# Expert layers of a fused attention and mixture-of-experts kernel: w1 blocks stationary, 256 tokens moving, routing once a pair

**Profile.** How to read it: one execution, slowest core, us unless ns; L and a number is a source line. 1 busy time by engine, 2 the same in 40 slices (tenths; PEclk the granted TensorE clock), 3 DMA queues, 4 the chain that set the end, 5 groups by cost and what they waited for, 6 DMA issues and landing times.

```text
span 1581.8 us, 27887 instructions
## 1 busy us (share of the span) xinstructions
PE 1516.5 (96%) x9414; PEld 1325.5 (84%) x9415; DVE 846.4 (54%) x2117; ACT 616.5 (39%) x977; POOL 208.4 (13%) x165
## 2 busy tenths in 40 slices
PE   7999999999994999999999999978999999999996
PEld 7999999999993888888888888866888888888885
DVE  5677777777752646555566646444235345243321
ACT  4445445545541424434344424323234244243321
POOL 0001101100135101101111101012011111011100
PEclk9999999999995999999999999998999999999998
DMA  3323324323324222230333132212313334113110
GB/s 99 103 76 119 121 75 132 97 78 85 106 94 153 107 74 82 95 145 32 147 141 130 54 147 76 100 45 77 153 45 141 146 126 168 47 35 145 47 43 26
DMA packets 79418, 154.60 MB, mean 98 GB/s; under 512 B 40348, under 2 KB 44444, under 8 KB 71200
## 3 DMA queue, kind: packets, MB, share of 16 engines
q1 hardware_dynamic: 60064, 62.03, 13.6%
q10 hardware_dynamic: 8208, 59.00, 9.3%
q0 software_dynamic: 11120, 33.24, 5.4%
HBM read 121.01 MB, written 37.24 MB: 100 GB/s over the span
## 4 chain that ended last, share of the span: by engine, by line
PE 95%; DVE 2%; DMA 1%; issue 1%; POOL 0%; SPq 0%; ACT 0%; DVEq 0%; POOLq 0%; ACTq 0%
PE ps L1026 10%; PE ps L1126 10%; PE ps L1108 9%; PE ps L1110 9%; PE ps L1109 9%; PE ps L1128 9%; PE ps L1127 9%; PE ps L996 7%; PE ps L1116 4%; PE ps L968 3%; PE ps L1083 2%; PE ps L969 2%; PE ps L970 2%; PE ps L1095 2%; PE ps L982 2%; PE ps L1089 1%
## 5 line engine op out<-in xcount | busy, mean ns | idle before, releaser
L589 ACT ACTIVATE h_sb<-ps 128x512 f32<-128x512 f32 x160 | 95.7, 598 | 509.2 <-PE ps L1110 509.2
L1126 PE MATMUL ps<-w_hi,hT_hi 128*128 128x512 f32 x640 | 263.6, 412 | 0.0
L1108 PE MATMUL ps<-w_hi,xT_hi 128*128 128x512 f32 x640 | 259.2, 405 | 3.0 <-DVE xT_lo L887 3.0
L1110 PE MATMUL ps<-w_hi,xT_lo 128*128 128x512 f32 x640 | 252.4, 394 | 0.0
L1109 PE MATMUL ps<-w_lo,xT_hi 128*128 128x512 f32 x640 | 251.3, 393 | 0.0
L1128 PE MATMUL ps<-w_hi,hT_lo 128*128 128x512 f32 x640 | 250.0, 391 | 0.0
L1127 PE MATMUL ps<-w_lo,hT_hi 128*128 128x512 f32 x640 | 249.4, 390 | 0.0
L894 DVE TENSOR_TENSOR hT_lo<-ps,hT_hi 128x512 fp32r<-128x512 f32 x160 | 110.4, 690 | 250.7 <-ACT hT_hi L594 250.7
L1026 PE MATMUL ps<-kv_sb,q_feat 128*128 128x81 f32 (+1 forms) x1280 | 157.5, 276 | 0.8 <-DVE kv_sb L692 0.3
L1026 PEld LDWEIGHTS ps<-kv_sb,q_feat 128*128 128x128 f32 (+1 forms) x1280 | 144.0, 184 | 12.4 <-issue 3.1
L775 DVE TENSOR_TENSOR w_lo<-raw,w_hi x60 | 137.6, 2293 | 31.3 <-ACT w_hi L499 19.6
(11 more groups left out here) (150 smaller groups left out, 2287.9 us busy)
## 6 DMA issues: line engine op xcount, KB each, us to landing
raw<-w ACTq DMA_DIRECT2D x56, 1024.0 KB, 8.3
xs<-routed SPq DMA_DIRECT2D x82, 264.0 KB, 2.7
qk<-qk_in SPq DMA_DIRECT2D x64, 320.0 KB, 4.0
vv<-v_in SPq DMA_DIRECT2D x32, 256.0 KB, 3.3
raw<-w SPq DMA_DIRECT2D x8, 1024.0 KB, 6.0
v_last<-v_last_in SPq DMA_DIRECT2D x32, 64.0 KB, 2.8
routed<-ys_out,pos_i POOLq DMA_INDIRECT x41, 4.2
out<-ys,id_i POOLq DMA_INDIRECT x41, 3.9
```

Of the source, the lines that this page charges most:

```text
L589: a.activation(h_sb[:, half * BANK:(half + 1) * BANK], ps_H[half], ACT.Relu).then_inc(s_Hsb[l], 1)
L1108: t_.matmul(ps_H[half], xT_hi[:, k, :], hi[:, k, cols], start=(k == 0), stop=False)
L1110: last = t_.matmul(ps_H[half], xT_lo[:, k, :], hi[:, k, cols], start=False, stop=(k == KT - 1))
L1126: t_.matmul(ps_Y, hT_hi[:, f, :], hi[:, f, :], start=(f == 0), stop=False)
```

**Starting point.**

| what | value |
| --- | --- |
| time, median of 3 (lowest to highest) | 1581.32 us (1579.66 to 1583.49) |
| the profiled execution: time, span | 1583.56 us, 1581.8 us |
| PE, DVE, ACT, POOL busy | 96%, 54%, 39%, 13% |
| chain that ended last | PE 95%, DVE 2%, DMA 1% |
| first expert matmul of layer 1, last expert matmul of layer 2 | at 504.6 us, at about 1568 us |
| PE records in 600 to 1080 us (layer 1) | 2489, busy 463.71 of 480 us |
| PE records in 1110 to 1540 us (layer 2) | 2104, busy 430.00 of 430 us |
| PE waits for the transfer of xs (two, where the layers begin) | 28.9 us, the longest 17.7 us |
| tiles in each layer (160 evictions of half an h, two layers) | 40 |
| conversions of w_hi, layer 1: 7 us windows in which one expert's first begins | 514, 598, 647, 731, 787, 829, 885, 955 us |
| the same, layer 2 (the last expert has none) | 1081, 1165, 1207, 1263, 1305, 1403, 1452 us |

**Reference program.**

```python
def _moe2_ref(x, w_gate, w1, w2):            # the second layer; the first has a sigmoid gate as well
    logits = x @ w_gate
    expert_idx = np.argmax(logits, axis=1)
    ...
    for e in range(E):
        mask = expert_idx == e
        xe = x[mask]
        h = np.maximum(xe @ w1[e], 0.0)
        ye = h @ w2[e]
        out[mask] = gate_w[mask, None] * ye
```

**Patch.** A unit is now a pair of tiles, 256 tokens (w = 2), or the odd last tile of an expert (w = 1); an expert has at least one pair. In the first product a block of w1 (128x128) is stationary and the 256 (or 128) tokens of x move, so that h comes out transposed: ReLU and the hi part are one ScalarE instruction from PSUM, ReLU and the lo part one VectorE instruction. The transposes and the buffer of h are gone. The second product is as before, once for each tile. Routing for the second layer is done once a unit, always for two tiles. The lo part of the weights is written over the raw weights, in two such buffers instead of one raw and two lo; the pieces of the next expert are issued by SyncE, in the queue of the xs loads, when the expert before the current one is done with its weights, and all four are split in the first pair of an expert. During attention 16 DMAs more preset rows of the two tables.

```diff
             if wait:
                 eng.wait_ge(s_plan[l], 1)
             with eng.Fori(0, E // 2) as pair:
                 for par in range(2):
-                    n = eng.value_load(plan[l][0:1, bass.ds(pair * 2 + par, 1)], min_val=1, max_val=CAP // P)
-                    s0 = eng.value_load(plan[l][0:1, bass.ds(pair * 2 + (par + E), 1)], min_val=0, max_val=CAP // P + E)
+                    n = eng.value_load(plan[l][0:1, bass.ds(pair * 2 + par, 1)], min_val=1, max_val=CAP // (2 * P))
+                    u0 = eng.value_load(plan[l][0:1, bass.ds(pair * 2 + (par + E), 1)], min_val=0, max_val=UNITS)
+                    odd = eng.value_load(plan[l][0:1, bass.ds(pair * 2 + (par + 3 * E), 1)], min_val=0, max_val=1)
                     if start is not None:
-                        start(par, pair, s0)
+                        start(par, pair, u0)
                     with eng.Fori(0, n) as j:
-                        body(par, pair, s0 + j, j)
-                    if end is not None:
-                        end(par, pair, n)
-
...
+                for e in range(E):
+                    sp.dma_start(routed[l][e * CAP + P:e * CAP + 2 * P, :], nobody_row[:, :]).then_inc(s_pre[l], 16)
+                load_pairs(pairs_loaded, pairs_loaded + 1)
+                pairs_loaded += 1
             for c in range(PIECES):
                 load_pairs(pairs_loaded, pairs_loaded + 2)
                 pairs_loaded += 2
-                load_piece(sp, c, 0)
+                load_piece(sp, c, 0, 0)
             load_pairs(pairs_loaded, HEADS // 4)
+            sp.wait_ge(s_lgsb, B)
+            sp.wait_ge(s_xold, B)
             for c in range(PIECES):
-                sp.wait_ge(s_wlo, c + 1)
-                load_piece(sp, c, 1)
+                load_piece(sp, c, 1, 1)
             for l in range(2):
                 sp.wait_ge(s_plan[l], 1)
...
+                def load_rows(w, par, pair, u, j, u0, l=l):
+                    sp.wait_ge(s_xsfree[l], u + 1)
+                    row = (pair * 2 + par) * CAP + j * (2 * P)
+                    if w == 2:
+                        sp.dma_start(xs[:, :, :], routed[l][bass.ds(row, 2 * P), :].rearrange("(t p) d -> p t d", p=P)).then_inc(s_xs[l], 16)
+                    else:
+                        sp.dma_start(xs[:, 0, :], routed[l][bass.ds(row, P), :]).then_inc(s_xs[l], 16)
+                    if w == 2:
+                        with sp.If(j < 1):
+                            refill(par, pair, u0, l)
+                def refill(par, pair, u0, l):
+                    g = pair * 2 + (l * E + par)
+                    guard = ExitStack()
+                    if par == 0:
+                        guard.enter_context(sp.If(pair > 0))
+                    elif l == 1:
+                        guard.enter_context(sp.If(pair < E // 2 - 1))
+                    with guard:
+                        nxt = nc.s_assert_within(
+                            g + 1, 0, 2 * E - 1, skip_runtime_bounds_check_because="the branch bounds it")
+                        wait_alone(sp, s_wlo, g * PIECES + PIECES // 2)
+                        wait_alone(sp, s_H[l], u0 * 4)
+                        for c in range(PIECES // 2):
+                            load_piece(sp, c, nxt, 1 - par)
+                        wait_alone(sp, s_wlo, g * PIECES + PIECES)
+                        wait_alone(sp, s_Y[l], u0 * 2)
+                        for c in range(PIECES // 2, PIECES):
+                            load_piece(sp, c, nxt, 1 - par)
                 expert_loops(sp, l, load_rows, start=other_fills, wait=False)
...
+            def send_next(w, par, pair, u, j, u0):
+                wait_alone(pool, s_ysout, u + 1)
+                wait_alone(pool, s_pos2, u + 1)
+                for t in range(2):
+                    scatter(routed[1], last_row, pos_i[:, t:t + 1], ys_out[:, t, :], s_sent2)
...
+                def unit(w, par, pair, u, j, u0, l=l):
+                    hT_hi_part(u, 0, w)
                     if l == 0:
+                        yT_copy(u, 0)
+                    hT_hi_part(u, 1, w)
                     if l == 0:
+                        yT_copy(u, 1)
+                    split_next(w, l, par, pair, j, 0)
+                    hT_hi_part(u, 2, w)
+                    if l == 0:
+                        send_copy(u)
+                    split_next(w, l, par, pair, j, 1)
+                    hT_hi_part(u, 3, w)
+                    if l == 0:
+                        route_exp(u)
...
+                link(v_.tensor_scalar(tiles_f[:, :], cnt_i[:, :], 2.0, None, ALU.max))
+                link(v_.tensor_copy(tiles_i[:, :], tiles_f[:, :]))
+                v_.tensor_scalar(plan[l][:, 0:E], tiles_i[:, :], 1, None, ALU.arith_shift_right)
+                link(v_.tensor_scalar(plan[l][:, 3 * E:4 * E], tiles_i[:, :], 1, None, ALU.bitwise_and))
+                link(v_.tensor_tensor(units_f[:, :], plan[l][:, 0:E], plan[l][:, 3 * E:4 * E], ALU.add))
+                link(v_.tensor_tensor_scan(ends_f[:, :], ones_e[:, :], units_f[:, :], 0.0, ALU.mult, ALU.add))
...
+                def xT_lo_part(u, t, l=l):
+                    dve.wait_ge(s_Thi[l], u * 2 + (t + 1))
+                    cols = slice(t * P, (t + 1) * P)
+                    v_.tensor_tensor(xT_lo[:, :, cols], ps_T.rearrange("p (k t) -> p k t", t=P), xT_hi[:, :, cols],
+                                     ALU.subtract).then_inc(s_Tlo[l], 1)
+                def hT_lo_part(u, q, w, l=l):
+                    dve.wait_ge(s_HThi[l], u * 4 + (q + 1))
+                    v_.scalar_tensor_tensor(hT_lo[:, 2 * q:2 * q + 2, 0:w * P], h_block(q, w), 0.0,
+                                            hT_hi[:, 2 * q:2 * q + 2, 0:w * P], ALU.max, ALU.subtract).then_inc(s_HTlo[l], 1)
+                def evict(u, t, w, l=l):
+                    if t == 0:
+                        dve.wait_ge(s_xsfree[l], u + 2)
+                        if l == 0:
+                            dve.wait_ge(s_ysout, u + 1)
+                        else:
+                            dve.wait_ge(s_out, u * 32 + 32)
+                        v_.tensor_copy(ys[:, 0:w, ID], meta[:, 0:w, 0])
+                        if w == 1:
+                            v_.memset(ys[:, 1, ID:ID + 1], NOBODY)
+                        if l == 1:
+                            v_.tensor_copy(id_i[:, 0:w], meta[:, 0:w, 0])
+                            if w == 1:
+                                v_.memset(id_i[:, 1:2], int(NOBODY))
+                    dve.wait_ge(s_Y[l], u * 2 + (t + 1))
+                    if t < w:
+                        v_.tensor_scalar(ys[:, t, 0:DM], ps_Y[t], meta[:, t, 1:2], None, ALU.mult).then_inc(s_ys[l], 1)
+                    else:
+                        v_.memset(away[:, 2:3], 0.0).then_inc(s_ys[l], 1)
...
+                def unit(w, par, pair, u, j, u0, l=l):
+                    hT_lo_part(u, 0, w)
+                    hT_lo_part(u, 1, w)
+                    split_next(w, l, par, pair, j, 0)
+                    hT_lo_part(u, 2, w)
                     if l == 0:
+                        take_logits(u)
+                        choose_next(u)
+                    split_next(w, l, par, pair, j, 1)
+                    hT_lo_part(u, 3, w)
+                    split_next(w, l, par, pair, j, 2)
+                    xT_lo_part(u + 1, 0)
                     if l == 0:
+                        route_b_next(u)
+                    evict(u, 0, w)
+                    xT_lo_part(u + 1, 1)
+                    split_next(w, l, par, pair, j, 3)
+                    evict(u, 1, w)
+                    dve.wait_ge(s_ys[l], u * 2 + 4)
+                    take_meta(u + 1)
...
+                def first_product(u, q, w, par, l=l):
                     hi, lo = w1_of(w_hi[par]), w1_of(w_lo[par])
+                    if q == 0:
+                        pe.wait_ge(s_Tlo[l], u * 2 + 2)
+                    elif q == 3:
+                        pe.wait_ge(s_HTlo[l], u * 4 + 1)
+                    for f in (2 * q, 2 * q + 1):
+                        o = h_block(q, w)[:, f % 2, :]
+                        cols = slice(f * P, (f + 1) * P)
+                        for k in range(KT):
+                            t_.matmul(o, hi[:, k, cols], xT_hi[:, k, 0:w * P], start=(k == 0), stop=False)
+                            t_.matmul(o, lo[:, k, cols], xT_hi[:, k, 0:w * P], start=False, stop=False)
+                            last = t_.matmul(o, hi[:, k, cols], xT_lo[:, k, 0:w * P], start=False, stop=(k == KT - 1))
+                    last.then_inc(s_H[l], 1)
...
+                def second_product(u, t, w, par, fs, l=l):
                     hi, lo = w2_of(w_hi[par]), w2_of(w_lo[par])
+                    rows = slice(t * P, (t + 1) * P)
+                    if fs[0] == 0:
+                        pe.wait_ge(s_ys[l], u * 2 + (t + 1))
                     for f in fs:
...
+                def unit(w, par, pair, u, j, u0, l=l):
+                    first_product(u, 0, w, par)
```

(92 more changed lines are left out.)

320 lines of the change are left out of this document (123 added, 197 removed).

**Effect.** New time over old: 1.0232, so slower.

| | time (median, range) | against the kernel before |
| --- | --- | --- |
| before | 1580.82 us (1579.66 to 1583.49) | |
| after | 1617.33 us (1615.84 to 1620.76) | ratio 1.0232 (95% interval 1.021 to 1.0253) |

The change makes the kernel 36.5 us slower. The page of the kernel after begins like this. Its costliest group is one of the three matmul lines of the first product. (PE is TensorE, PEld its loads of stationary data, DVE VectorE, ACT ScalarE, POOL GpSimd, SP SyncE; a q behind the name is the engine's queue.)

The account below looks back on a forecast made before the run. The prediction took PE to bound the kernel in the expert layers. Pairs -45, odd tiles +40, xs +20, layer starts +10 and seam +6 sum to +31 us on 1581: 1612 us, range 1582 to 1650.

Parts of the forecast that it names:

- Pairs: First product of two tiles: 11.5 us instead of 11.0, but 1.8 us of transposes go; about 37 pairs, -45 us.
- Odd tiles: Odd last tiles of experts: still 96 matmuls, 9.6 us against 5.5; about +5.7 us each, seven give +40 us.
- a wait of 1.3: End of an odd unit: the next unit waits for a ScalarE copy (0.6 us) and a VectorE subtraction (0.7).
- xs behind the weight pieces inside the layers: Expert starts: two pieces and a double xs land some 16 us later, PE wants xs after 14 or 17; +20 us.
- Starts of the layers and the seam: Layer starts: four pieces ahead of the first xs, +10 us together; routing two tiles and two scatters at the seam, +6.
- the collision with the pieces: Where a layer starts, four weight pieces (24 us) go ahead of the first xs in its queue: +10 us together.
- Routing once a pair: Routing for the second layer, done once a pair: leaves PE's work as it was, no term in the sum.

Follow-up runs that it names:

- the last variant: Changed kernel with odd units with x stationary, weight pieces early at the seam and late at the start, first row transposes in two PSUM banks: 1554.10 us (0.9837).

**Why the prediction was right, and which of its steps failed.**

The forecast was 1612 us (1582 to 1650) and slower; 1617 was measured. The main cause is the odd last tile of an expert. Its first product still takes 96 matmuls, now with 128 columns each. Half the columns of a pair brought the time of one only from 0.12 to 0.11 us, so the product takes 10.7 us where the 24 matmuls of 512 columns took 5.4. With the odd tiles computed the old way inside the new kernel, the time fell by 47.6 us (1612.2 to 1564.6 us), more than the change lost in all. 23.7 us of it are the four odd tiles of layer 2. In layer 1, 5.9 us are waits of PE on its own issue that went with them, and about 3 us more (an estimate) the half clock behind those waits.

- **Pairs: forecast -45 us, about right.** The step said that a pair saves four blocks of transposes and pays 0.5 us in shorter matmuls, 1.2 us net. Two tiles took 24.54 us and a pair takes 23.38, so 37 pairs give -43 us. With the odd tiles computed the old way, layer 2 with its 18 pairs is 19.0 us shorter than before the change, 1.06 us for each pair. With all odd tiles left out of both kernels the changed one is 24 us faster (1476.3 against 1500.4 us). Some 20 us of that are waits for weights (13.3 us) and half clock behind them (about 7, an estimate) that only the kernel before with its shortened experts has, so this pair of runs confirms the direction only. What is left, some 4 us, is small because the changed form still pays for the seam and the starts and has 9.4 us of waits on its own issue.
- **Odd tiles: forecast +40 us for seven, at 5.7 each. The mechanism was right, the size too small.** The terms that the forecast names (9.6 against 5.5 us of matmuls, 0.9 less and 0.45 more for transposes, a wait of 1.3) add up to 5.0 and not 5.7. There are six odd tiles: 37 pairs and seven would be 81 tiles, and the two layers have 80. In layer 2 one takes 18.7 us against 12.3, +6.4; four make +26. In layer 1 one takes 24.7 against 13.7, +11; two make +22. Of the 6.4 us, 5.2 are the narrow matmuls, which take 0.11 us each and not the 0.10 of the forecast. The sum, +48, has two parts that the forecast did not have. An odd unit of layer 1 is routed for two tiles, about 1.4 us (an estimate, from 13.7 less 12.3). And behind the 128-column matmuls and the small matmuls of the routing, PE ran at 1.2 GHz for 7 us in each odd unit of layer 1. When the odd units moved 256 columns instead, the clock stayed at 2.4 GHz and layer 1 got 4 us shorter with more work in it. The wait of 1.4 us behind each odd unit was forecast (1.3) and is there: when the transposes were placed earlier, six such waits went, 8.5 us, and the kernel took 1614.2 us, 3 us less.
- **xs behind the weight pieces inside the layers: forecast +20 us, measured 0. This is the step that failed.** It took the 6.0 us from issue to landing of a 1 MB piece as the time that each of several pieces adds. That is a latency. Issued one behind the other, four pieces moved at about 400 GB/s (401 inside layer 2, 390 to 413 at the seam), about 2.6 us each. In one such place of layer 2 the load of xs behind them landed 6.6 us before PE wanted it, and PE never waited for xs inside a layer.
- **Starts of the layers and the seam: forecast +16 us (10 + 6), measured about +21** (seam +16.9, first product of layer 1 3.9 us later). For the time between the layers, the seam, the collision with the pieces was rightly seen, but in part for the wrong reason. At the seam the pieces also stretched scatters that GpSimd issues in another queue, from 2.7 to 8.3 us; so the order in one queue is not all of it, and what is in flight in one queue slows another. Issued 11 us earlier, right behind the last product of layer 1, the same pieces left the seam 9.0 us shorter (and the kernel took 1612.2 us, 5 us less). The rest is the chain for two tiles: a second block of row transposes with its copy and subtraction (2.6 us at each start), and a second block of output transposes and a second scatter (2.5 us at the seam). The 3.9 us at the start of layer 1 understate it: in the profiled execution of the kernel before, attention ended 5.6 us later, behind a fall of the clock. In a form of the changed kernel whose attention ended as late (479.1 us) the first product came 33.7 us behind it, against 24.9 before. Like for like the start costs about 9 us and both together about 26.
- **Not forecast:** two waits of PE on its own issue in layer 1, 5.9 us together, near the entries into the second and the third expert; the first was followed by 6 us at half clock. They are in every form of the changed kernel (with the odd units left out there are three, 9.4 us) but not in the two where the odd unit is computed the old way. Their cause was not found.
- **Routing once a pair: forecast to leave PE's work as it was.** A pair of layer 1 takes 26.2 us against 2 x 13.7, so it gains the same 1.2 us as in layer 2, where nothing is routed. For pairs the forecast held; for the odd units of layer 1, routed as two tiles, it did not. Busy VectorE fell by 56 us, off the path.

So it was in part luck that the sum came out near, because errors nearly cancelled: 20 us for a wait that is not there, against some 8 us more for odd tiles, 6 for issue, 5 for the seam and the start, and 2 for pairs: 31 - 20 + 21 = 32 us. The two profiled spans differ by 32.8 us, the medians by 36.5. The 4 us between these two are that the profiled execution of the kernel before was 2.7 us slower than its median, and that of the kernel after 0.9 us faster. The fall of the clock in attention, which only the former has, is a likely cause: its mean granted clock is 0.975, as in the one repetition of the kernel before that took 1583.3 us, and those of 1579 to 1581.5 us have 0.977 to 0.979. There is no profile of one of these, so this is not shown.

The change was worth having with two corrections: odd tiles computed the old way, and the weight pieces moved away from the two moments when the layer's start hangs on small transfers. With them, and the first transposes in two banks, the kernel took 1554.1 us, 27 us less than before.

**What to carry to other kernels.**

When the stationary operand changes from data to weights, the number of matmuls is fixed by the weights, and the token count only sets their width: price the narrowest case (the tail of each group) by the start-to-start time of narrow matmuls in the trace, and keep the old order for it where that is cheaper. Read the time from issue to landing as a latency, and the rate of back-to-back transfers from GB/s over a stretch in which they run. Large prefetches belong where nothing small is awaited: issuing them 11 us earlier was worth 9 us of the seam here.

**What the runs showed of the hardware.**

**Narrow matmuls.** With one load of stationary data each, the distance from one fp32r matmul to the next was, at 2.4 GHz, 0.227 us for 512 columns, 0.12 for 256 and 0.11 for 128. The Trainium skill (TensorE: Matmul & The Clock Gate, section "Back-to-back issue gap") gives about 81 ns at 128 columns and 131 ns at 512 for a sustained stream of weight loads and matmuls. No such stream in these traces runs as fast; the measured figures decide here. At 1.2 GHz the distance was 0.213 us for 128 columns (from 819.8 to 821.9 us) and 0.213 us for 256 as well (from 592.2 to 596.9 us). So below 256 columns fewer columns brought almost nothing at either clock, and what one such matmul costs at the least doubled nearly with the period of the clock.

**The clock fell while PE counted as busy.** It fell from 2.4 to 1.2 GHz in a stretch where the page has PE busy 4.00 of 4.00 us, behind 128-column matmuls mixed with the routing's 8-column ones. In layer 2, with the same 128-column matmuls and no routing, it held. So the narrow matmuls alone did not bring it, and with 256 columns in their place both falls were absent. But they are not needed either. With the odd unit computed the old way, one of its two places in layer 1 still has a fall, from 810.1 to 813.5 us, behind sixteen 8-column matmuls and with no narrow expert matmul near:

```profile
810.00:814.00 4.00, 4.00 (x16) 2.87 (x15) 2.23 (x11) 1.27 (x3) 0.00 (x0) 0.57 0.82 291
```

In the last variant the same place has none. The same kind of fall stands at about 470 us, in the last numerators of attention, in the profiled executions of the kernel before and of five of the variants: in four of these six attention ends about 5 us later with it, in two about 2 us. It is absent in the kernel after, where the clock falls only once PE is idle, and in three variants. What decides this was not found.

**VectorE held up by GpSimd.** At the end of attention the kernel after has a subtraction of 40 elements in each partition that takes 3.39 us instead of 0.2, while GpSimd finishes a split of weights:

```profile
475.48 4.55 POOL L457 TENSOR_TENSOR w_lo<-w_raw,w_hi 128x2048 fp32r<-128x2048 f32 x1
```
```profile
476.48 0.20 DVE L736 TENSOR_REDUCE top<-lg 128x5 f32<-128x40 f32 x1
476.70 3.39 DVE L738 TENSOR_TENSOR shifted<-lg,top 128x40 f32<-128x40 f32 x1
```

The reduction ahead of it, with one input, ran in 0.20 us beside the same GpSimd instruction; the subtraction, with two inputs in SBUF, ended when GpSimd did (480.03 us). The Trainium skill (SBUF — State Buffer, section "SBUF: two separate sides") says that a VectorE instruction with two SBUF inputs and a GpSimd instruction that reads SBUF share a pair of ports, which the one that starts first holds for its whole instruction while the other blocks. This trace agrees, with 3.2 us. So do others: where attention ended later, the same subtraction took 1.10 us (256 columns in the odd units) and 0.67 us (odd units left out) and again ended when GpSimd did, and in the kernel before, where GpSimd was done 1.0 us ahead, it took 0.20 us. It is why attention's earlier end brought so little: of the 5.6 us, 3.2 were lost at once.
